# Delta rule in small row tiles, with y made by token and turned by identity products

## What was changed

Solve and within run in tiles of 32 rows by 32 columns, one for each batch, straight from `x_mat` and `p_mat`; the spread copies on ACT are gone. q times state gives y by token, in the bank that also holds k times state. ACT copies y into `y_tok`, two identity products turn it, and ACT copies it into the stage. The second update tensor `u_row` is gone; the state's update keeps its wide products. k and q are loaded once, into a ring of three tiles, instead of once for gram and once for the steps. Each tile begins with a burst of 12 idle products after the wait for its inverse; each step has one idle product instead of two.

```diff
-WARM = 2
+WARM = 1
@@ tensor: solve
+                if s == 0:
+                    pe.wait_ge(x_ready, TURNS * tau + TURNS)
                 pe.wait_ge(z_ready, q + 1)
                 for u in range(U):
-                    last = nc.tensor.matmul(hz_ps[:, u], x_blk[:, c, U * g + u], z[:, g, u],
-                                            start=True, stop=True)
+                    for b in range(B):
+                        last = nc.tensor.matmul(hz_ps[quad(b), D * u:D * u + D],
+                                                x_mat[quad(b), tau % 2, HEADS * c + U * g + u],
+                                                z[quad(b), g, u], start=True, stop=True)
@@ tensor: q_state
-                for s in range(V * B):
-                    for r in range(HALVES):
-                        nc.tensor.matmul(y_ps[g][half(r), s // B, s % B], state[rows(r), g, D * s:D * s + WIDE],
-                                         kq_run[rows(r), c, 1, B * V * g + s],
-                                         start=(s == 0), stop=False, skip_group_check=True)
+                for v in range(V):
+                    for b in range(B):
+                        for r in range(HALVES):
+                            last = nc.tensor.matmul(y_at(r, v, b), kq[rows(r), slot(tau, c), 1, B * (V * g + v) + b],
+                                                    state[rows(r), g, v, b],
+                                                    start=(v == 0), stop=False, skip_group_check=True)
@@ tensor: within
-                for u, r, v in slots:
-                    last = nc.tensor.matmul(y_ps[g][half(r), v].rearrange("p b t -> p (b t)"),
-                                            u_row[:, g, D * u:D * u + WIDE],
-                                            p_blk[:, c % 2, U * g + u].rearrange("p b t -> p (b t)"),
-                                            start=False, stop=True, skip_group_check=True)
+                pe.wait_ge(q_done, q + 1)
+                if q + 1 < NQ * T:
+                    pe.wait_ge(z_ready, q + 2)
+                by_event()
+                for v in range(V):
+                    for r in range(HALVES):
+                        for b in range(B):
+                            last = nc.tensor.matmul(y_at(r, v, b), p_mat[quad(b), tau % RING, HEADS * c + U * g + V * r + v],
+                                                    u_blk[quad(b), g, V * r + v, b],
+                                                    start=False, stop=True, skip_group_check=True)
+            def turn_y(q):
+                pe.wait_ge(y_copied, q + 1)
...
+                for r in range(HALVES):
+                    last = nc.tensor.matmul(turn_ps[0:V * D, P * r:P * r + P], y_tok[:, q % 2, r], ident[:],
+                                            start=True, stop=True)
@@ tensor: the steps
-                    gram = tau + 2 < T and 0 <= fill < 4
-                    if (tau, s) == (0, 0):
-                        keep_warm(BURST)
-                    elif (tau, s) == (1, 0):
-                        pe.wait_ge(gram_used, 4 * (tau + 2))
-                        pe.wait_ge(inv_ready, 1)
+                    if tau and s == 0:
+                        pe.wait_ge(inv_ready, tau)
                         by_event()
-                        keep_warm(BURST)
-                    elif gram:
-                        pe.wait_ge(gram_used, 4 * (tau + 2) + fill)
-                        keep_warm(WARM)
+                        keep_warm(warm_ps[:], BURST)
                     solve(tau, c, g)
...
-                    if gram:
+                    if tau + 2 < T and 0 <= fill < 4:
                         gram_fill(tau + 2, fill)
                     q_state(tau, c, g)
...
-                    if not gram:
-                        if tau + 2 < T and fill == 4:
-                            pe.wait_ge(gram_used, 4 * (tau + 2) + 4)
-                        keep_warm(WARM)
+                    if q:
+                        turn_y(q - 1)
+                    keep_warm(warm_ps[:], WARM)
                     update(tau, c, g)
                     within(tau, c, g)
@@ scalar
+            def copy_y(tau, c, g):
+                q = index(tau, c, g)
+                act.wait_ge(y_done, q + 1)
+                nc.scalar.activation(y_tok[:, q % 2], ky_ps[:, :, Y_AT:Y_AT + V * D], ACT.Copy).then_inc(y_copied, 1)
+            def copy_turned(q):
...
+                nc.scalar.activation(y_stage[0:V * D, :, g, P * c:P * c + P],
+                                     turn_ps[0:V * D, 0:HALVES * P].rearrange("p (r n) -> p r n", r=HALVES),
+                                     ACT.Copy).then_inc(t_copied, 1)
@@ vector: updates
-                dve_tt(u_row[:, g, 0:U * D].rearrange("p (u d) -> p u d", u=U), hz_ps,
-                       wgt[:, tau, cg:cg + U].unsqueeze(2).broadcast_to([P, U, D]), ALU.mult).then_inc(u_ready, 1)
@@ vector: the steps
-                    if fill == 6 and tau + 1 < T:
+                    if s == NQ - 1 and tau + 1 < T:
                         turn_x(tau + 1, 0, half_k)
                         turn_x(tau + 1, half_k, C)
```

More of the change, by code:

```diff
@@ L147, in delta_rule @@
-        gram_bank = pb("gram_bank", [P, BANK])
-        ks_ps = pb("ks_ps", [P, HALVES, BANK])
-        hz_bank = pb("hz_bank", [P, BANK])
+        y_tok = sb("y_tok", [P, 2, HALVES, V * D])
+        state = sb("state", [P, G2, V, B, D])
+        y_stage = hand.stage[:].rearrange("p (r g n) -> p r g n", r=HALVES, g=G2)
+        ky_ps = pb("ky_ps", [P, HALVES, BANK])
+        hz_ps = pb("hz_ps", [P, BANK])
         st_bank = [pb(f"st_bank{g}", [P, BANK]) for g in range(G2)]
-        y_bank = [pb(f"y_bank{g}", [P, BANK]) for g in range(G2)]
@@ L157, in delta_rule @@
+        early_banks = [ky_ps[:, 0], ky_ps[:, 1], hz_ps[:], turn_ps[:], st_bank[0][:], st_bank[1][:], warm_ps[:], turn_ps[:]]
         masks_loaded, beta_loaded = sem("masks_loaded"), sem("beta_loaded")
-        kq_gram_loaded = [sem(f"kq_gram_loaded{c}") for c in range(CT)]
+        ident_zeroed, ident_loaded = sem("ident_zeroed"), sem("ident_loaded")
         k_norm_loaded = [sem(f"k_norm_loaded{i}") for i in range(RING)]
-        kq_loaded = [sem(f"kq_loaded{c}") for c in range(CT)]
+        kq_loaded = [sem(f"kq_loaded{i}") for i in range(RING * CT)]
@@ L167, in delta_rule @@
[L167 to L172, removed]
+        n_turned_ready, inv_ready = sem("n_turned_ready"), sem("inv_ready")
+        x_ready = sem("x_ready")
+        pool_step, dve_step = sem("pool_step"), sem("dve_step")
@@ L188, in index, with slot, fill_of, bank_of @@
             return NQ * tau + G2 * c + g
-        slots = [(V * r + v, r, v) for v in range(V) for r in range(HALVES)]
+        def slot(j, c):
+            return CT * (j % RING) + c
+        def fill_of(bank):
+            return bank.rearrange("p (a c g v k) -> p a c g v k", a=2, c=2, g=G2, v=V)
+        def bank_of(j, f):
+            return early_banks[4 * j + f] if j < 2 else side_ps[:]
         STEPS = 2 * (C - 1)
-        def substitute(eng, tt, j, own, step, done):
-            for r in range(C - 1, 0, -1):
+        def rounds(eng, tt, j, own, step, done, first, last):
+            for r in range(first, last, -1):
                 shape = [P, r, C - r]
@@ L214, in norm_slot, with load_kq @@
             return (j, 16) if j < RING else (0, 16 * (j - RING + 2))
-        def load_kq(q, j, c):
+        def load_kq(q, j, c, r):
             n = 2 * G2 * V * B * C
-            for r in range(HALVES):
[L219 to L226, removed]
+            q.dma_start(kq[rows(r), slot(j, c)].rearrange("p a s t -> p (a s t)"),
+                        kq_t[j, r][:, c * n:(c + 1) * n]).then_inc(kq_loaded[slot(j, c)], 16)
         @block.sync
         def _(sp):
[L230 to L236, removed]
             def load_norm(j):
@@ L248, in load_kv @@
                              kv_n[j][:, c * m:(c + 1) * m]).then_inc(kv_loaded[c], 16)
[L250 to L254, removed]
             def store_y(tau, cp):
[L258 to L263, removed]
+                sp.wait_ge(t_copied, index(tau, 2 * cp + 1, 1) + 1)
+                at = slice(TOK // 2 * cp, TOK // 2 * cp + TOK // 2)
+                sp.dma_start(x1[:, tau, at].rearrange("(q p) n -> p q n", p=V * D),
+                             y_stage[0:V * D].rearrange("p r g n -> p (r g) n")[:, :, at]
+                             ).then_inc(hand.y_stored[cp], 16)
             load_norm(0)
-            for c in range(2, CT):
-                load_kq(sp, 0, c)
+            for c in range(CT):
+                load_kq(sp, 0, c, 0)
             sp.dma_start(beta[:], beta_n.rearrange("t p n -> p t n")).then_inc(beta_loaded, 16)
@@ L271, in _ @@
             load_norm(1)
+            sp.wait_ge(ident_zeroed, 1)
+            for b in range(B):
+                sp.dma_start(ident[quad(b), quad(b)],
+                             consts[0:1, C + B:C + B + C * C].rearrange("o (i k) -> (o i) k", k=C)).then_inc(ident_loaded, 16)
```

(127 more changed lines are left out.)

161 lines of the change are left out of this document (63 added, 98 removed).

## What the kernel has to compute

```python
def _attn_ref(q, k, v, beta):            # (batch 4, heads 8, seq 768, head_dim 48)
    k_n = k / (np.linalg.norm(k, axis=-1, keepdims=True) + 1e-06)
    state = np.zeros((B, H, D, D))
    for t in range(S):
        kt, vt, bt = k_n[:, :, t], v[:, :, t], beta[:, :, t, None]
        y[:, :, t] = np.einsum('bhd,bhde->bhe', q[:, :, t], state)
        v_old = np.einsum('bhde,bhd->bhe', state, kt)
        state = state + bt[..., None] * np.einsum('bhd,bhe->bhde', kt, vt - v_old)
    return y
# x = y as 3072 tokens x 384 features, then two feed-forward layers (384 -> 2048 -> 384):
#   layer 1: g = P(h) / (Q(h) + 1e-6), h = x @ w_in;   x = g @ w_out
#   layer 2: g = h * tanh(softplus(h)), h = x @ w_in;  out = g @ w_out
```

## The kernel as it stood

| | |
|---|---|
| time, median of 3 runs | 1170.51 us (1156.23 to 1177.81) |
| time of the profiled execution | 1173.33 us |
| its span | 1171.5 us |
| mean granted PE clock | 0.943 |
| busy PE / DVE / ACT / POOL | 1071.8 / 950.9 / 766.7 / 171.6 us |
| last idle product of the delta rule (`keep_warm`) | starts at 318.1 us |
| end of DVE's inversion of tile 0 | 51.2 us |
| turn of tile 1's gram for GpSimd (`n_turned`), start | 56.5 us |
| steps of the delta rule in 155 to 266 us | 22 (176 update records, 8 a step) |

### One profiled run, no edit

One profiled execution on the slowest core, in us unless ns is written; L12 is line 12 of the kernel. 1 busy time (PEld: TensorE's weight loads), 2 busy tenths in 40 slices (PEclk: granted clock), 3 DMA queues, 4 the chain that ended last, 5 costly groups with the idle time before them and its releaser, 6 DMA issues.

```text
span 1171.5 us, 22278 instructions
## 1 busy us (share of the span) xinstructions
PE 1071.8 (91%) x9321; PEld 870.6 (74%) x9366; DVE 950.9 (81%) x1045; ACT 766.7 (65%) x1039; POOL 171.6 (15%) x328
## 2 busy tenths in 40 slices
PE   5388999999888899999999999889999999999997
PEld 3276877877766677787787777668888888888885
DVE  4965567554569999999999999999887888878785
ACT  1535456466367687777867768687676767667664
POOL 2088787780000000000000000000000000000000
PEclk7588889996899999999999999999999999999999
DMA  7625447343021010000101003230010101010000
GB/s 198 185 62 159 137 111 192 97 110 124 22 87 54 1 55 1 25 30 0 54 0 54 1 1 108 81 107 28 1 55 1 54 0 54 1 54 1 25 4 27
DMA packets 30489, 69.03 MB, mean 59 GB/s; under 512 B 4160, under 2 KB 11840, under 8 KB 30400
## 3 DMA queue, kind: packets, MB, share of 16 engines
q1 hardware_dynamic: 30144, 66.98, 19.2%
q10 hardware_dynamic: 256, 0.79, 0.3%
HBM read 53.60 MB, written 14.16 MB: 58 GB/s over the span
## 4 chain that ended last, share of the span: by engine, by line
DVE 35%; PE 33%; issue 3%; ACT 2%; DVEq 0%; ACTq 0%
PE o_ps L837 6%; PE o_ps L838 5%; PE o_ps L839 5%; PE h_ps L837 5%; PE h_ps L839 5%; PE h_ps L838 5%; DVE val L1022 5%; DVE val L1041 5%; DVE val L1054 5%; DVE g_lo L1060 5%; DVE den L1014 5%; DVE den L1049 5%; DVE pa L1020 4%; PE h_ps L881 0%; ACT den L901 0%
## 5 line engine op out<-in xcount | busy, mean ns | idle before, releaser
L910 ACT ACTIVATE g_hi<-val 128x1024 fp32r<-128x1024 f32 x96 | 102.0, 1062 | 99.7 <-DVE val L1054 93.6
L837 PE MATMUL o_ps<-g_hi,w_hi_late 128*128 128x512 f32 x288 | 116.8, 405 | 20.5 <-DVE g_lo L1060 20.4
L837 PE MATMUL o_ps<-g_hi,w_hi_early 128*128 128x512 f32 x288 | 114.8, 399 | 14.3 <-ACT stage L947 9.2
L1054 DVE SCALAR_TENSOR_TENSOR val<-den,val 128x1024 f32<-128x1024 f32 x96 | 117.7, 1226 | 10.7 <-DVE den L1049 0.5
L1060 DVE SCALAR_TENSOR_TENSOR g_lo<-val,g_hi 128x1024 fp32r<-128x1024 f32 x96 | 117.6, 1225 | 1.6 <-ACT g_hi L910 1.5
L837 PE MATMUL h_ps<-x_hi,w_hi_early 128*128 128x512 f32 x288 | 112.2, 390 | 2.0 <-DVE val L1022 2.0
L837 PE MATMUL h_ps<-x_hi,w_hi_late 128*128 128x512 f32 x288 | 112.5, 391 | 1.6 <-DVE w_lo_late L88 1.6
L838 PE MATMUL o_ps<-g_lo,w_hi_late 128*128 128x512 f32 x288 | 113.8, 395 | 0.0
L839 PE MATMUL o_ps<-g_hi,w_lo_early 128*128 128x512 f32 x288 | 113.5, 394 | 0.0
L838 PE MATMUL o_ps<-g_lo,w_hi_early 128*128 128x512 f32 x288 | 113.4, 394 | 0.0
L839 PE MATMUL o_ps<-g_hi,w_lo_late 128*128 128x512 f32 x288 | 113.3, 393 | 0.0
(11 more groups left out here) (111 smaller groups left out, 2360.2 us busy)
## 6 DMA issues: line engine op xcount, KB each, us to landing
w_raw<-w SPq DMA_DIRECT2D x16, 768.0 KB, 6.1
kv_run<-kv_n SPq DMA_DIRECT2D x24, 384.0 KB, 4.6
x_raw<-x_dram SPq DMA_DIRECT2D x12, 768.0 KB, 5.8
kq_run<-kq_t SPq DMA_DIRECT2D x44, 192.0 KB, 3.5
kq_gram<-kq_t SPq DMA_DIRECT2D x40, 192.0 KB, 6.7
x_dram<-stage SPq DMA_DIRECT2D x24, 192.0 KB, 4.0
x_dram<-stage SPq DMA_DIRECT2D x6, 768.0 KB, 4.3
out<-stage SPq DMA_DIRECT2D x5, 768.0 KB, 4.1
```

Source lines behind the costliest of these rows:

```text
L837: nc.tensor.matmul(dst, hi, rhs_hi, start=first, stop=False)
L910: act_fn(g_hi[:, n % 2], val[:, n % 2], ACT.Copy, scale=-1.0).then_inc(g_hi_ready, 1)
L1054: dve_stt(val[:, e], den[:, e], 2.0, val[:, e], ALU.subtract, ALU.mult).then_inc(g_ready, 1)
```

## A guess before measuring

PE was taken to set the delta rule's step, then GpSimd's inversion at some 38 us a tile, ending near 284 us instead of 320 us; about 34 us off 1170.5 us gave 1137 us, range 1116 to 1163.

## Measured

Slower: a run takes 3.3% more time than it did.

The kernel after took 1200.72 us (median of 4 runs, 1199.30 to 1206.38) against 1174.16 us for the kernel before beside it: a ratio of 1.033, 95% interval 1.021 to 1.045. The change made it slower, by about 3%. The profiled execution has a span of 1197.5 us. PE's last `update` starts at 344.9 us; before it started at 319.1 us, so the 26 us lie in the delta rule, and the layers behind it are unchanged.

What follows compares the result with a forecast made beforehand.

Steps and rivals of the forecast that it cites:

- 3.9 us a step: Delta rule on PE: the new step time forecast after net savings of about 1.2 us from 5.05 us.
- about 35 us a tile: Delta rule on PE: forecast tile time with the burst of 12 idle products, instead of 40 to 43 us.
- solve 0.5 us estimated: Solve on PE in small tiles: estimated at 0.5 us a step, against 1.1 us before.
- q 0.4: q times state on PE in small tiles: estimated at 0.4 us a step, against 1.2 us before.
- within 0.5: Within product on PE in small tiles: estimated at 0.5 us a step, against 0.7 us before.
- the turn 0.7: Two identity products added to each PE step: estimated to cost 0.7 us.
- 284 us predicted for the end of the delta rule: Last tile starts near 250 us and, at 4.2 us a step, ends near 284 us, instead of near 320 us.
- The gain: Delta rule: about 1.2 us less a step on PE; about 34 us of 1170.5 us for the whole kernel.
- mean step of 5.05 us: Baseline PE step in the kernel before's steady tiles: 111 us hold 22 steps, PE busy about nine tenths.
- The one idle product that went: One idle product removed from each PE step: claimed to save 0.4 us.
- GpSimd's inversion is the next limit: GpSimd inverting five tiles bounds the faster delta rule: some 38 us a tile, last inverse ready near 246 us.
- The named danger, the granted clock: Delta rule: less PE work leaves the clock at 0.5, ending near 1180 us; slower by over 2% given 0.10.

## Afterwards

### Why the prediction was wrong

The prediction was 1137 us (1116 to 1163), faster by 34 us; the kernel took 1200.7 us against 1174.2 us, slower by 3.3% (2.1 to 4.5%).

**The main cause.** PE runs out of instructions. From 58 us to the last state update PE was busy for 211.9 us, 26.3 us less than before, but idle for 75.1 us instead of 22.8 us: 52.3 us more idle time turn the gain into a loss of 26 us. The change turns each step from about 180 PE instructions into about 290, most of them on tiles of 32 or 48 rows. PE's instructions come by DMA in packets of 16,384 bytes, 256 at a time, never less than 3.3 us apart in any run and little more than one packet ahead of PE; an undisturbed step of the new kernel is through 290 in 3.68 us, that is 256 in 3.25 us, and a step with a gram fill has 128 more, which take 1.0 us. So PE stops at the borders between packets, in the middle of products that wait for nothing: 30 stops of over 0.7 us, 58.1 us together, each ended 1.2 to 1.6 us after a packet landed, against 2 stops and 1.6 us before. With solve and within wide again and the rest of the change kept, PE had some 92 instructions a step fewer and more work; the stops fell to 22.4 us, PE's idle time to 32.1 us, the last update began 37 us earlier, and the time went from 1200.7 to 1172.9 us (from 1.033 to 1.006 of the kernel before). The Trainium skill ("Trainium Architecture — The Big Picture", section "The software stack") gives 64 bytes for an instruction, with which the packet's size and the spacing of the stops agree. The same section says that the instruction streams are moved into the engines' memory when the program is loaded; the trace shows packets of the instruction queue all through the execution, 85 in this one, so that is not the whole of it, and here the measurement decides.

**Its second half: data in the way.** A packet that starts behind k, v and q transfers comes late. Six stops of 3.3 to 4.3 us, 23 us together, followed packets that started 5.1 to 8.7 us after the last one, with the DMA engines 63 to 100% busy. With these loads cut and no PE instruction changed the kernel took 1175.6 us, 25 us less, and those long stops were gone; PE was idle for 13.7 us less, and busy for 12.3 us less with the same work, at a clock of 0.89 instead of 0.83. Nearly the same cut left the kernel before where it was (ratio 1.003, 0.997 to 1.008); its PE needs about 4.18 us for 180 instructions, so it reaches the border later. The two halves overlap and do not add up to two separate sums.

**The step that failed: "3.9 us a step", and so about 35 us a tile.** It was measured at 6.15 us in the mean, 49 us a tile. The sum took PE's busy time by groups as the whole cost of PE and left out the rate at which it is fed. The new groups themselves were sized well: solve 0.5 us estimated and 0.52 us measured, q 0.4 and, without a pause of 0.27 us at a packet border, about 0.5, within 0.5 and 0.54, the turn 0.7 and 0.68 at the full clock. Taking the 58 us of stops from the last update's 344.9 us gives 287 us, near the 284 us predicted for the end of the delta rule; that is arithmetic and no run.

**The gain was also over-sized.** The prediction compared groups estimated at the full clock with a mean step of 5.05 us that holds slower stretches, and took 1.2 us a step. Like with like, both undisturbed at the full clock, the step went from 4.18 to 3.68 us: 0.5 us, 24 us for 48 steps. From the start of one group to the next, the three products went from 2.61 to 1.67 us, so 0.9 us less and not 1.6, 0.2 us of what stayed being a wait for ACT's copy of y. The one idle product that went was worth some 0.24 us and not 0.4, an estimate from the same starts (0.39 us from k times state to the next group after, 0.87 us with two idle products before).

**That GpSimd's inversion is the next limit, at 38 us a tile: not reached.** Its work was read rightly, 36.6 to 36.8 us a tile measured, but tiles of PE took longer, and GpSimd waited 42.9 us in all, in three waits, each of which ended when DVE had turned the next tile's gram.

**The named danger, the granted clock: real, but not the cause.** The clock in the delta rule was 0.83, before 0.86. A low clock costs time through PE's busy time, and that was 26.3 us less than before. With three idle products a step instead of one the clock was 0.90 and the time stayed at 1201.3 us. The prediction gave 1180 us for this danger, two to three tiles at half the clock. That is nearer to the measured time than its forecast, but by luck, for the supply of instructions is not in it. How strong the clock is for the old form was seen by accident: with each step's two long idle products replaced by 56 short ones it sat at 0.54 and the old kernel took 1268.9 us.

**What stays open.** Which density makes PE stop is not settled. Short idle products added to the kernel before brought it to 288 instructions a step, but its wide products, at a clock of 0.76, stretched the mean step to 6.7 us, and only 5 us of stops appeared. So the number alone is not enough. What starts a packet was not found: it can start as much as some 290 instructions ahead of its border or only when PE has stopped there, and 12 of the 30 stops followed packets that no data stood in front of. Whether the higher clock with wide products (0.95) or with light loads (0.89) came from the fewer stops was not tested: both came together.

### What to carry to other kernels

Cutting a product into small tiles saves array time and multiplies instructions: before doing it, count PE instructions for each microsecond of its work and compare with the closest spacing of instruction packets in the trace (here 256 in 3.3 us). Staying under that rate is not yet safe: with wide products, some 200 instructions in a mean step of 5.4 us, 22.4 us of stops remained. An idle time put down to "issue" in the middle of a run of products without a wait, at equal distances in instructions, points to missing instructions, and less array work did not mend it here: with the turn products left out the stops stayed at 56 us. Split a difference into PE's busy and idle time first: here busy fell and idle rose. Take baselines at the same granted clock as the estimate, and keep bulk loads away from stretches that are dense in instructions.

### What the runs showed of the hardware

- Instruction packets of 16 KB started no closer than 3.3 us in ten kernels. In the kernel after each took 0.9 to 1.5 us itself, and at the stops PE went on 1.2 to 1.6 us after one had landed.
- PE was served little more than one packet ahead: none in the delta rule started with more than some 290 instructions left before its border.
- Data delays them: with the DMA engines full in the 3 us ahead they started up to 8.8 us after the one before, with the DMA engines idle up to 6.2 us (kernel after); with the loads cut no stop of 3 us or more was left.
- PE can be busy all the time at the lower level: with 56 short products (32x32 by 8 columns) in the place of two long ones it was busy for 10.00 of 10 us and was granted 0.50, that is 1.2 GHz.
- Unstopped, 16 small f32 products of 32x32 by 48 took 0.52 us at the full clock (kernel after), where 4 of 128x128 by 48 took 1.09 us (kernel before).
